# Level 2 of a chunked linear attention taken with the upper burst of small matmuls, copies placed anew

**Profile.** How to read it: one execution, slowest core, us unless ns; L and a number is a source line. 1 busy time by engine, 2 the same in 40 slices (tenths; PEclk the granted TensorE clock), 3 DMA queues, 4 the chain that set the end, 5 groups by cost and what they waited for, 6 DMA issues and landing times.

```text
span 1055.2 us, 22704 instructions
## 1 busy us (share of the span) xinstructions
PE 1008.0 (96%) x9540; PEld 845.4 (80%) x9540; DVE 488.8 (46%) x686; ACT 313.2 (30%) x628; POOL 457.9 (43%) x367
## 2 busy tenths in 40 slices
PE   3897998999999999999999999999999999999997
PEld 3787897788878888788888888888888888888886
DVE  8799786345444634554235615326225234244110
ACT  2353333222322422322243422321322322312211
POOL 7698686565545565455223422223122222222121
PEclk9999999999999999999999999999999999999999
DMA  6552343122322322230043210100100100100000
GB/s 241 191 190 97 121 134 116 68 69 68 100 99 93 103 73 69 86 118 33 3 151 90 89 60 1 59 2 1 60 1 1 60 0 1 60 1 1 30 1 30
DMA packets 24131, 73.08 MB, mean 69 GB/s; under 512 B 4768, under 2 KB 7776, under 8 KB 24032
## 3 DMA queue, kind: packets, MB, share of 16 engines
q1 hardware_dynamic: 24032, 71.64, 20.3%
HBM read 61.10 MB, written 9.44 MB: 67 GB/s over the span
## 4 chain that ended last, share of the span: by engine, by line
PE 89%; DVE 6%; issue 3%; ACT 1%; DMA 0%; DVEq 0%; ACTq 0%; SPq 0%
PE ps_gate L434 9%; PE ps_val L434 9%; PE ps_down L434 9%; PE ps_gate L436 9%; PE ps_val L436 9%; PE ps_gate L435 9%; PE ps_val L435 9%; PE ps_down L436 9%; PE ps_down L435 9%; PE ps_level L500 4%; DVE r_level L813 2%; DVE pair_prod L836 1%; PE ps_val L547 1%; PE ps_val L564 1%; PE ps_level L516 1%
## 5 line engine op out<-in xcount | busy, mean ns | idle before, releaser
L1020 POOL TENSOR_TENSOR h_lo<-h_raw,h_hi 128x512 fp32r<-128x512 f32 (+1 forms) x156 | 207.4, 1330 | 473.6 <-ACT h_hi L647 473.6
L783 DVE TENSOR_TENSOR h_raw<-h_raw,ps_val 128x512 f32<-128x512 f32 (+1 forms) x156 | 100.8, 646 | 461.4 <-PE ps_val L436 461.2
L434 PE MATMUL ps_gate<-x_hi,gate_hi 128*128 128x512 f32 (+1 forms) x468 | 181.3, 387 | 3.4 <-issue 2.3
L647 ACT ACTIVATE h_hi<-h_raw 128x512 fp32r<-128x512 f32 (+1 forms) x156 | 93.5, 600 | 296.1 <-DVE h_raw L783 296.0
L434 PE MATMUL ps_val<-x_hi,val_hi 128*128 128x512 f32 (+1 forms) x468 | 176.8, 378 | 1.4 <-DVE h_raw L783 1.4
L434 PE MATMUL ps_down<-h_hi,down_hi 128*128 128x512 f32 (+1 forms) x468 | 176.5, 377 | 1.6 <-POOL h_lo L1020 1.6
L436 PE MATMUL ps_gate<-x_lo,gate_hi 128*128 128x512 f32 (+1 forms) x468 | 176.5, 377 | 0.2 <-issue 0.2
L435 PE MATMUL ps_gate<-x_hi,gate_lo 128*128 128x512 f32 (+1 forms) x468 | 176.2, 377 | 0.0
L435 PE MATMUL ps_val<-x_hi,val_lo 128*128 128x512 f32 (+1 forms) x468 | 175.6, 375 | 0.0
L436 PE MATMUL ps_val<-x_lo,val_hi 128*128 128x512 f32 (+1 forms) x468 | 175.6, 375 | 0.0
L435 PE MATMUL ps_down<-h_hi,down_lo 128*128 128x512 f32 (+1 forms) x468 | 174.8, 373 | 0.0
(11 more groups left out here) (103 smaller groups left out, 1089.5 us busy)
## 6 DMA issues: line engine op xcount, KB each, us to landing
r_block<-in_r_blk_dram SPq DMA_DIRECT2D x24, 768.0 KB, 4.7
staging<-in_weights_dram SPq DMA_DIRECT2D x36, 384.0 KB, 3.7
chunk_in<-in_a_t_dram SPq DMA_DIRECT2D x24, 512.0 KB, 3.5
chunk_in<-in_a_n_dram SPq DMA_DIRECT2D x24, 384.0 KB, 4.3
chunk_in<-x_dram SPq DMA_DIRECT2D x6, 768.0 KB, 5.5
out_dram<-x_out SPq DMA_DIRECT2D x6, 768.0 KB, 4.1
x_dram<-x_out SPq DMA_DIRECT2D x5, 768.0 KB, 6.8
x_raw<-y_last SPq DMA_DIRECT2D x132, 8.0 KB, 3.0
```

Source lines behind the costliest of these rows:

```text
L434: nc.tensor.matmul(dst, w_hi, x_h, start=first, stop=False)
L647: nc.scalar.activation(h_hi[:, f % 3, 0:WIDTH[t]], h_raw[:, f % 2, 0:WIDTH[t]], ACT.Copy).then_inc(h_hi_done, 1)
L783: nc.vector.tensor_tensor(h_raw[:, f % 2, 0:WIDTH[t]], h_raw[:, f % 2, 0:WIDTH[t]], ps_val[:, 0, 0:WIDTH[t]], ALU.mult)\
L1020: nc.gpsimd.tensor_tensor(h_lo[:, f % 3, 0:WIDTH[t]], h_raw[:, f % 2, 0:WIDTH[t]], h_hi[:, f % 3, 0:WIDTH[t]].bitcast(F32), ALU.subtract). ...
```

**Starting point.**

| | before |
|---|---|
| median of the runs | 1053.1 us (1051.2 to 1056.46) |
| the profiled execution | 1057.27 us |
| its span, first to last instruction | 1055.2 us |
| TensorE busy | 1008.0 us, 96%, 9540 matmuls and 9540 weight loads |
| DVE / ACT / POOL busy | 488.8 / 313.2 / 457.9 us |
| mean granted TensorE clock | 0.993 |
| end of layer 1's attention | at about 513 us |

**Reference program.**

```python
def _attn_ref(r, k, v, w, u):          # B=4, H=8, S=768, D=48
    for t in range(S):
        cur = np.einsum('bhd,bhe->bhde', u[None] * kt, vt)
        y[:, :, t] = np.einsum('bhd,bhde->bhe', rt, state + cur)
        state = w[None, :, :, None] * state + np.einsum('bhd,bhe->bhde', kt, vt)

def _moe_ref(x, w_gate, w_val, w_out): # 3072 tokens, 384 -> 1536 -> 384
    g = x @ w_gate
    return silu(g) * (x @ w_val) @ w_out

def reference(...):
    x = attention output as (B*S, H*D)
    x = _moe_ref(x, layer 1)
    return _moe2_ref(x, layer 2)       # the same after an RMS norm with a gain
```

**Patch.** The lower burst keeps levels 0 and 1 (FIRST_TWO); the upper one gets level 2, level 3 and the sums, and stands at UPPER 0.5. Level 3 gets columns of its own (384), so that it need not wait for the copy of level 2. take_third now waits for sums_done and runs right ahead of take_high, at the upper burst. The shares of several other pieces change. The first two chunks, ahead of the loop, keep their order.

```diff
-UPPER = 0.6
+UPPER = 0.5
...
-MULTIPLY, DECAY, TAKE_LOW, SUM_STATE = (0.2, 0.2), 0.1, (0, 0.4), 0.2
-SUM_PAIRS, TAKE_BLOCK, SCALE_R = (0.45, 0.45), 0.4, (0.4, 0.97, 0.97, 0.97)
-TAKE_THIRD = 0.4
-FOR_CARRIED, FOR_SUMS, WEIGH, SCALE_K = 0.6, 0.1, (0.55, 0.95), (0, 0.7, 0.7, 0.77)
+MULTIPLY, DECAY, TAKE_LOW, SUM_STATE = (0.2, 0.2), 0.1, (0, 0.35), 0.2
+SUM_PAIRS, TAKE_BLOCK, SCALE_R = (0.45, 0.45), 0.25, (0.4, 0.87, 0.97, 0.97)
+FOR_CARRIED, FOR_SUMS, WEIGH, SCALE_K = 0.45, 0.1, (0.55, 0.97), (0.05, 0.75, 0.75, 0.77)
...
-            at = (0, 128, 256, 256)[l]
+            at = l * HP * CH // 4
...
-                elif l == LOW:
-
-                    pe.wait_ge(low_in, (LOW - 1) * (g + 1))
+                elif l == FIRST_TWO and g >= SIZES[0]:
+
+                    pe.wait_ge(low_in, FIRST_TWO * (g + 1))
+                elif l == LOW and g < SIZES[0]:
+                    pe.wait_ge(low_in, FIRST_TWO * (g + 1))
                     pe.wait_ge(third_in, g + 1)
...
-                            for l in range(LOW if g < NCH else 0):
+                            for l in range(FIRST_TWO if g < NCH else 0):
                                 level(g, l)
...
-                            level(g, LOW)
+                            for l in range(FIRST_TWO, LEVELS):
+                                level(g, l)
                             sums(g)
...
-                act.wait_ge(low_in, (LOW - 1) * (g + 1))
+
+                if g < SIZES[0]:
+                    act.wait_ge(low_in, FIRST_TWO * (g + 1))
+                else:
+                    act.wait_ge(sums_done, g + 1)
...
-                if g < SIZES[0]:
-                    act.wait_ge(level_done, LEVELS * g + LEVELS)
-                else:
-                    act.wait_ge(sums_done, g + 1)
+                act.wait_ge(level_done, LEVELS * g + LEVELS)
...
-                        if g < NCH and spot(g, TAKE_THIRD) == t * SLOTS + s:
+                        if g < NCH and HIGH_AT[g] == t * SLOTS + s:
                             take_third(g)
-                        if g < NCH and HIGH_AT[g] == t * SLOTS + s:
                             take_high(g)
...
-                    dve.wait_ge(level_done, LEVELS * g + LOW)
+                    dve.wait_ge(level_done, LEVELS * g + (LOW if g < SIZES[0] else FIRST_TWO))
```

More of the change, by code:

```diff
@@ L27 @@
 LOW = 3
+FIRST_TWO = 2
 POWERS = 6
@@ L821, in take_low @@
                 if l == 0:
-                    dve.wait_ge(level_done, LEVELS * g + LOW)
+                    dve.wait_ge(level_done, LEVELS * g + (LOW if g < SIZES[0] else FIRST_TWO))
                     dve.wait_ge(a_mat_zero, 1)
                     reach(dve, y_done, g - 1)
-                reach(dve, low_in, (LOW - 1) * g + l)
+                reach(dve, low_in, FIRST_TWO * g + l)
                 nc.vector.copy_predicated(by_slot(a_of(g)).rearrange("p s h (b x l) -> p s h b x l", x=2, l=L)[:, :, :, :, 1, :],
@@ L944, in _ @@
             dve.wait_ge(masks_in, 16 * 2)
-            for l in range(LOW - 1):
+            for l in range(FIRST_TWO):
                 take_low(0, l)
```

**Forecast.** TensorE bounds nearly everywhere, DVE from 62 to 104 us. Gaps 5.3, clock 1.6, high_in -0.9 and narrow tiles 5.6 make 11.6 us; less 0.9 taken back, 1053.1 - 10.7 = 1042.4 us, range 1036 to 1049.5.

**After the run.**

| | before | after |
|---|---|---|
| median | 1052.93 us (1051.20 to 1056.46) | 1041.66 us (1040.17 to 1043.42) |
| profiled execution, its span | 1057.27, 1055.2 us | 1043.42, 1041.3 us |

The medians are of four executions each; the profiled executions lie 4.3 and 1.8 us above them.

What follows compares the result with a forecast made beforehand.

Steps and rivals of the forecast that it cites:

- The bursts move and cost the same: Lower and upper bursts: about 2.33 and 1.74 us after the change, the sum unchanged, so a term of 0.
- The gaps: Wide tiles' lower bursts: waits for 256-instruction blocks inside a burst cost 6.8 us, some 1.5 stay; gain 5.3 us.
- The clock behind chunk 10: Behind chunk 10's lower burst: the half-clock stretch of 3.3 us goes with the long burst; gain 1.6 us.
- at most one stretch at 0.50: Sign of being right, whole program: at most one stretch at 0.50 clock before the end.
- The later high_in: Chunks 12, 16, 20: high_in 1.1 us later delays take_block, carried waits about 0.3 us each; -0.9 us (0 to -3).
- the places at 0: Wide tiles: the earlier slots of the upper burst, loads and scaling cost nothing; 0 us (-1 to +0.5).
- down 11's h_lo: Chunks 12, 16, 20: down 11 needs h_lo about 0.2 us after it is there; no wait, cover nearly gone.
- The first two tiles: Narrow tiles: gains of 3.4, 1.9 and 0.8 us less 0.5 for later high_in, together 5.6 us.
- The 0.9 us that I took back for the median: Whole kernel: 0.9 us off the gain, in case the median's run has a slow-clock stretch fewer.
- The gaps stay: Rival, chance 0.11: gaps aren't tied to blocks inside bursts, a new layout has as many; -0.6 us, 1053.7 us.
- slower through take_block: Rival, chance 0.05: high_in's delay spreads through DVE into take_block and carried at each tile's end; some 1058 us.
- The narrow tiles give nothing: Rival, chance 0.12: narrow tiles and clock give nothing, DVE and POOL set the pace through 171 us; 1048.7 us.

Runs made afterwards that it cites:

- the shift by 152: Kernel before with 38 float32 matmuls of chunk 1's level 0 given again, moving all behind by 152 instructions: 1053.21 us in a single execution.
- The shift runs: Early matmuls given again, same output: kernel before moved by 216 or 152 instructions, 1050.42 and 1053.21 us; changed kernel moved by 128, 1044.52 us.
- the split alone: Changed kernel with all shares of the kernel before (UPPER 0.6), so only level 2 in the upper burst and the own columns: 1048.65 us, 0.9970.
- the kernel with the copies doubled: Changed kernel with ACT copying level 2 a second time into a spare tile ahead of take_third, from chunk 2 on: 1052.12 us, 0.9987.

**Why the prediction was right, and where it was not.**

- **The bursts move and cost the same**: right, 2.31 and 1.75 us against 2.33 and 1.74, the term is 0.
- **The gaps**: right in size, and in cause nearly. 6.8 us were to go in the wide tiles, by the first profile. What I took back for chunks 18 and 23 (1.5 us; the prediction says two blocks and lists three, with chunk 8's) did not come: there is no wait in the wide tiles at all. That a block lies inside a burst is not enough: the packets of both blocks had landed 3.8 and 5.8 us before TensorE came to them. Both this and chunk 11 of the shift by 152 are luck of the packet's start, which my theory did not have. The Trainium skill's "Runtime: NRT & Kernel Launch", Instruction fetch mechanics, gives blocks of 256 instructions and says that crossing one is mostly hidden. The shift runs agree with the block; the hiding does not hold in a burst of small matmuls, where the earlier trace rows and the shift runs show up to 2.3 us for a crossing, most of them over 1.0.
- **The clock behind chunk 10**, 1.6 us: the step was sound for the profile at hand, but not for the kernel. The kernel before has that gap without the slow clock in its other profile. And "at most one stretch at 0.50" is wrong: after has two, in chunks 4 and 8 (busy time by stretch, columns as in the earlier trace rows):
```profile
94.30:97.50 3.20, 3.20 (x29) 3.11 (x22) 2.34 (x4) 2.24 (x7) 3.17 (x2) 0.50 0.39 155
...
159.20:165.80 6.60, 5.99 (x134) 5.40 (x135) 4.33 (x6) 1.49 (x5) 3.35 (x3) 0.50 0.19 47
```
- **The later high_in**, -0.9 us in chunks 12, 16 and 20: right in mechanism, wrong in victim. Take_block came 0.73 us later and not 1.1, which left carried its cover. What was hit first is the scaled r behind take_block, 0.5 us in each of the three with the old places, and this is what the new places repair. DVE has three such products behind take_block in both kernels. In the split alone the first, level 1's, ran beside POOL's product of weigh_k (line 1053, from 252.19 us, 1.07 ahead of the tile's last large matmul) and took 1.42 us. In after POOL has two more scale_k ahead of it, its product begins 1.03 us behind that matmul, and DVE's first product takes 0.42 us; no wait follows (timelines of DVE, POOL and PE of after, chunk 12):
```profile
250.69 0.74 DVE L854 COPY_PREDICATED a_mat<-in_block,ps_val 128x512 f32<-128x512 int32 x1
251.31 3.27 DVE L816 TENSOR_TENSOR r_level<-chunk_in,pow_up 128x256 f32<-128x256 f32 x3
...
252.29 2.01 POOL L1053 TENSOR_TENSOR pair_prod<-chunk_in,w_block 128x768 f32<-128x768 f32 x1
...
251.26 0.39 PE L436 MATMUL ps_down<-h_lo,down_hi 128*128 128x512 f32 x1
251.58 0.37 PE L549 MATMUL ps_val<-r_state,state_mid 48*48 48x64 f32 x6
```
  The failed step is the one that put the places at 0. They are worth 0 only together with a high_in that isn't late. I had costed the two apart, so that -0.9 was taken for the one and 0 for the other, where the pair has 0 and the split alone about -1.5 in the wide tiles. For the first tiles, where the larger part of the scaling's 6 us lies, the prediction had no term for the places at all.
- **down 11's h_lo**, "the cover is nearly gone": right, and it is the first to break when the copies grow.
- **The first two tiles**, 5.6 us: 5.65 against the first profile, but only 188.53 - 186.53 = 2.0 against the second. By the medians, 11.3 us less the wide part's 6.1 to 8.3, it is 3.0 to 5.2. That 5.65 agrees is luck. The parts went otherwise: the upper burst of chunk 4 waits 2.4 us for take_low 1, whose cover (2.9 us) I had looked at in the wide tiles alone, and the second stretch of half clock above, 6.6 us long behind chunk 8, costs about 3.3 us that I had not foreseen.
- **Against which profile?** The wide part's 8.3 us from the first profile hold 1.6 us of clock. From the second it is 317.66 - 311.57 = 6.1 us, which is what that profile's gaps come to (1.53 + 1.01 + 1.43 + 1.33 = 5.30, and 4 x 0.21), as against 6.8 - 0.9 - 1.5 + 1.6 = 6.0 forecast: the extra of 1.6 stood in for the 1.5 and 0.9 wrongly taken off. The 0.9 us that I took back for the median was too little for the clock, and the terms taken off made up for it.
- **The rivals.** "The gaps stay" fell by the shift runs, "slower through take_block" by chunk 12's rows; though the kernel with the copies doubled shows that a delay of 1.1 us more is enough to lose all of the gain, by h_lo, where I had put 3 us and carried. "The narrow tiles give nothing" is nearer than I thought by the second profile, where they gave 2 of 5.6 us, and out by the medians.

What stays open: what sets the start of a block's packet, so that one begins 4 us ahead of the block before it and another 8 us behind; and what decides whether the clock falls in the first 190 us.

**What to carry to other kernels.**

Where TensorE alternates large matmuls with bursts of small ones, count its instructions, and look whether the gaps that no engine ends lie at equal distances in that count. If so, look up the instruction queue's packets: a gap stands where a block goes through in less time than its packet needs. Bursts cut so that few blocks go through in under 4 us won all of the gaps among the large slots here, at two positions of the count; among the short slots of the first tiles, and where a packet began late, they did not. When a step moves, follow everything queued behind its wait, not the nearest consumer alone; and where a profile is one execution, take a second of the same kernel before you price a stretch of slow clock.

**What I had not expected of the hardware.**

- Some 200 instructions put in at the start move waits of 0.9 to 2.0 us from chunk to chunk through the whole kernel, with nothing else changed.
- In every trace here a block of TensorE's instructions had landed 1.2 us or more before its first one ran, and four packets in five (0.9 to 2.0 us long) began only when the block before was already running.
- The clock at 0.50 differs between executions of one kernel: four stretches of 3.4 us in the first profile of before, two (3.4 and 6.8 us) in the second, with the time up to 190 us apart by 3.65 us.
- A product of DVE slows down beside one of POOL. The tile's row for scale_r in the split alone, columns duration of one in ns (least, median, most):
```profile
L816 DVE TENSOR_TENSOR r_level<-chunk_in,pow_up x96: 410/422/2072, 5.2 to 479.1; 128x256 f32<-128x256 f32 x96
```
  In chunk 12 one of three took 1.42 us where its neighbours took 0.41, while POOL was at a product of 128x768; that POOL is the cause is argued from the overlap, not shown.
